# Batch 2's eight folds of w_in as float32r products of parts, with the splits moved on ScalarE and VectorE

### Which function is being tuned?

```python
def attention(q, k, v, tau):
    qn = q / (norm(q, axis=1) + 1e-06)
    kn = k / (norm(k, axis=1) + 1e-06)
    s = kn.transpose(0, 2, 1) @ qn / tau      # 256 x 256 for each batch
    a = softmax(s)                            # exp(s - max), over its sum + 1e-9
    return v @ a

def mlp(x, w_in, w_out):
    h = maximum(x @ w_in, 0)
    return h * h @ w_out

out = mlp(mlp(attention(q, k, v, tau).reshape(12160, 256), *layer1), *layer2)
```

### Which lines change?

Batch 2's folds take three float32r products for each float32 one. The probabilities' parts go to `p_parts`, which lies where `raw` lies. ScalarE rounds half a `w_raw` chunk into the first 512 columns of `wsh` at the end of the period before, and VectorE makes the rest into `wsl` (which lies where `w_raw` lies). `split_w` on ScalarE moves, for all 24 chunks, from ahead of `copy_v` to behind it, ahead of `relu21`. Batch 1's folds stay in float32.

```diff
+            p_parts = sb("p_parts", [P, 2, HALF], f32r, scope=early)
         raw = sb("raw", [P, 2, HALF])
@@ TensorE
+            def fold_by_parts(j):
+                c = j - QUADS
+                if c == 0:
+                    pe.wait_ge(probs_lo, 1)
+                pe.wait_ge(fold_taken, j)
+                pe.wait_ge(fold_lo, c + 1)
+                for ib in range(CB):
+                    ps = ps_t[:, ib * C:(ib + 1) * C]
+                    for jb in range(CB):
+                        at = slice(jb * C + ib * P, jb * C + (ib + 1) * P)
+                        hi, lo = wsh[:, c, jb * C:(jb + 1) * C], wsl[:, c, jb * C:(jb + 1) * C]
+                        nc.tensor.matmul(ps, p_parts[:, 0, at], hi, start=jb == 0, stop=False)
+                        nc.tensor.matmul(ps, p_parts[:, 0, at], lo, start=False, stop=False)
+                        mm = nc.tensor.matmul(ps, p_parts[:, 1, at], hi, start=False, stop=jb == CB - 1)
+                mm.then_inc(fold_ready, 1)
             def beside(k):
                 j = w_chunk(k)
-                if j is not None and 1 < j < 2 * QUADS:
+                if j is not None and 1 < j < QUADS:
                     fold(j)
+                if j is not None and QUADS <= j < 2 * QUADS:
+                    fold_by_parts(j)
@@ ScalarE
+            def split_probs():
+                act.wait_ge(probs_ready, 2)
+                copy(p_parts[:, 0, :], ps_t[:, :]).then_inc(probs_hi, 1)
+            def split_fold(j):
+                c = j - QUADS
+                act.wait_ge(w_loaded[c], 64)
+                act.wait_ge(p3_done, (PAIRS - 1) * QUADS + c + 1)
+                copy(wsh[:, c, 0:HALF], w_raw[:, c, 0:HALF]).then_inc(fold_hi, 1)
...
             def beside_mid(k):
...
-                j = w_chunk(k)
-                if j is not None:
-                    split_w(j)
                 if k == SOFT + 6:
-                    copy_probs(1)
+                    split_probs()
             def beside_late(k):
+                j = w_chunk(k)
+                if j is not None:
+                    split_w(j)
                 j = o_chunk(k)
...
+                j = w_chunk(k + 1)
+                if j is not None and QUADS <= j < 2 * QUADS:
+                    split_fold(j)
@@ VectorE
+            def split_probs():
+                dve.wait_ge(probs_hi, 1)
+                low(p_parts[:, 1, :], ps_t[:, :], p_parts[:, 0, :]).then_inc(probs_lo, 1)
+            def split_fold(j):
+                c = j - QUADS
+                dve.wait_ge(fold_hi, c + 1)
+                low(wsl[:, c, 0:HALF], w_raw[:, c, 0:HALF], wsh[:, c, 0:HALF]).then_inc(fold_lo, 1)
             def beside_mid(k):
...
                 if k == SOFT + 6:
                     invert_sums(1)
+                    split_probs()
             def beside_late(k):
...
                     add_raw(raw_half(k))
+                j = w_chunk(k + 1)
+                if j is not None and QUADS <= j < 2 * QUADS:
+                    split_fold(j)
```

More of the change, by code:

```diff
@@ L123, in attention_and_two_mlps @@
         p_sb, u_sb = sb("p_sb", [P, TILE]), sb("u_sb", [P, TILE])
+        with ExitStack() as early:
+            p_parts = sb("p_parts", [P, 2, HALF], f32r, scope=early)
         raw = sb("raw", [P, 2, HALF])
@@ L172, in attention_and_two_mlps @@
         fold_ready, fold_taken = sem("fold_ready"), sem("fold_taken")
+        probs_hi, probs_lo = sem("probs_hi"), sem("probs_lo")
+        fold_hi, fold_lo = sem("fold_hi"), sem("fold_lo")
         e_loaded = [sem(f"e_loaded{n}") for n in range(EARLY)]
```

### What did one profiled run look like?

One profiled execution on the slowest core, in us unless ns is written; L12 is line 12 of the kernel. 1 busy time (PEld: TensorE's weight loads), 2 busy tenths in 40 slices (PEclk: granted clock), 3 DMA queues, 4 the chain that ended last, 5 costly groups with the idle time before them and its releaser, 6 DMA issues.

```text
span 2081.9 us, 26112 instructions
## 1 busy us (share of the span) xinstructions
PE 2064.9 (99%) x9276; PEld 1724.7 (83%) x9276; DVE 1599.3 (77%) x2441; ACT 1194.8 (57%) x2059; POOL 1.7 (0%) x8
## 2 busy tenths in 40 slices
PE   8999999999999999999999999999999999999998
PEld 7788888888888888888888888888888888888887
DVE  5898888877878777777798777777777777777775
ACT  4765666555566555555566655555555555555554
POOL 0000000000000000000000000000000000000000
PEclk9999999999999999999999999999999999999999
DMA  9402021210211101101112011011011010110111
GB/s 321 117 16 71 31 80 43 58 30 11 56 45 21 31 11 41 31 11 31 46 31 85 0 41 41 1 41 40 1 41 36 5 41 10 32 41 1 40 21 20
DMA packets 223987, 86.90 MB, mean 42 GB/s; under 512 B 193488, under 2 KB 212944, under 8 KB 221296
## 3 DMA queue, kind: packets, MB, share of 16 engines
q1 hardware_dynamic: 219888, 84.73, 15.7%
q10 hardware_dynamic: 3968, 0.49, 0.2%
HBM read 60.29 MB, written 24.90 MB: 41 GB/s over the span
## 4 chain that ended last, share of the span: by engine, by line
PE 95%; DVE 3%; ACT 1%; issue 1%; DMA 0%; DVEq 0%; SPq 0%; ACTq 0%
PE bank L406 16%; PE bank L405 16%; PE bank L407 16%; PE bank L396 14%; PE bank L397 14%; PE bank L398 14%; PE bank L588 2%; PE bank L559 1%; DVE gl L884 1%; DVE g_sb L911 0%; PE bank L502 0%; PE bank L500 0%; PE bank L498 0%; PE bank L522 0%; DVE wsl L884 0%
## 5 line engine op out<-in xcount | busy, mean ns | idle before, releaser
L405 PE MATMUL bank<-gh,oh 128*128 128x512 f32 (+1 forms) x1536 | 594.9, 387 | 0.4 <-DVE gl L884 0.4
L406 PE MATMUL bank<-gl,oh 128*128 128x512 f32 (+1 forms) x1536 | 594.9, 387 | 0.0
L407 PE MATMUL bank<-gh,ol 128*128 128x512 f32 (+1 forms) x1536 | 594.8, 387 | 0.0
L396 PE MATMUL bank<-xh,wsh 128*128 128x512 f32 (+1 forms) x1344 | 525.7, 391 | 4.1 <-ACT p_sb L644 2.7
L397 PE MATMUL bank<-xl,wsh 128*128 128x512 f32 (+1 forms) x1344 | 520.8, 388 | 0.0
L398 PE MATMUL bank<-xh,wsl 128*128 128x512 f32 (+1 forms) x1344 | 520.6, 387 | 0.0
L884 DVE TENSOR_TENSOR gl<-g_sb,gh 128x512 fp32r<-128x512 f32 (+1 forms) x768 | 491.8, 679 | 3.3 <-ACT gh L644 3.2
L644 ACT ACTIVATE gh<-g_sb 128x512 fp32r<-128x512 f32 (+1 forms) x768 | 460.2, 620 | 16.8 <-DVE g_sb L911 16.7
L644 ACT ACTIVATE p_sb<-bank 128x512 f32<-128x512 f32 (+1 forms) x384 | 227.9, 593 | 333.6 <-PE bank L398 333.2
L911 DVE SCALAR_TENSOR_TENSOR g_sb<-g_sb 128x512 f32<-128x512 f32 (+1 forms) x576 | 395.5, 687 | 19.6
L405 PEld LDWEIGHTS bank<-gh,oh 128*128 128x128 f32 x1536 | 288.2, 188 | 58.8 <-DVE gl L884 1.0
(11 more groups left out here) (98 smaller groups left out, 914.9 us busy)
## 6 DMA issues: line engine op xcount, KB each, us to landing
y_mid<-xf SPq DMA_DIRECT2D x10, 1024.0 KB, 4.3
xf<-y_mid SPq DMA_DIRECT2D x10, 1024.0 KB, 5.3
out<-xf SPq DMA_DIRECT2D x160, 64.0 KB, 2.1
v_sb<-in_v SPq DMA_DIRECT2D x72, 128.0 KB, 3.2
qk<-in_q SPq DMA_DIRECT2D x12, 512.0 KB, 4.6
qk<-in_k SPq DMA_DIRECT2D x12, 512.0 KB, 5.5
w_raw<-in_moe_w_in SPq DMA_DIRECT2D x32, 128.0 KB, 3.9
o_raw<-in_moe_w_out SPq DMA_DIRECT2D x16, 256.0 KB, 5.1
```

The costliest lines, as they stand in the source:

```text
L396: nc.tensor.matmul(ps[:, 0:n], wsh[:, c, cols], ah, start=first, stop=False, skip_group_check=not first)
L405: nc.tensor.matmul(ps, oh[:, half, c, cols], gh[:, g, 0:n], start=first, stop=False)
L406: nc.tensor.matmul(ps, oh[:, half, c, cols], gl[:, g, 0:n], start=False, stop=False)
L407: return nc.tensor.matmul(ps, ol[:, half, c, cols], gh[:, g, 0:n], start=False, stop=last)
```

### What were the times without the change?

| | us |
|---|---|
| median of 3 runs | 2083.29 |
| profiled execution, its own time | 2083.72 |
| its span | 2081.9 |
| TensorE matmuls busy | 2064.9 (99%) |
| VectorE busy | 1599.3 (77%) |
| ScalarE busy | 1194.8 (57%) |
| chain that ended last, on TensorE | 95% |
| all PE rows of the folds (L559) in that chain | 1% |

### What was expected?

The prediction took TensorE to bound the kernel: -2.2 us from cheaper folds and +1.4 us from waits behind the moved and added splits gave -0.8 us, 2082.5 us, with a range of 2080.6 to 2084.6.

### Faster or slower?

The kernel needs nearly the same time, 0.23% less.

| | before | after |
|---|---|---|
| median, us | 2083.29 | 2078.39 |
| lowest to highest of 11 runs | 2082.7 to 2085.69 | 2077.92 to 2079.39 |
| span of the profiled execution, us | 2081.9 | 2076.5 |
| ratio | | 0.9977, interval 0.9969 to 0.9984 |

The kernel is 0.23% faster.

What follows compares the result with a forecast made beforehand.

Steps and rivals of the forecast that it cites:

- a loss of 1.4 us: Periods 48, 96 and 0: waits of TensorE from the moved and added splits, together about 1.4 us given back.
- A fold goes from 1.72 to 1.44 us, eight give 2.2 us: Batch 2's folds on TensorE: twelve float32r matmuls of 256 columns replace each float32 fold, saving 8 x 0.28 = 2.2 us.
- TensorE waits for nobody, so only its list or new waits count: Around batch 2's folds: TensorE issues a 512-column matmul about every 0.23 us; only a shorter list or added waits matter.
- Period 48 loses about 0.55 us: Period 48: take_y and splits put relu21 at about 608.05, 1.1 us late, and TensorE waits about 0.55 us.
- Period 96 loses about as much: Period 96: ScalarE has take_y, split_w and split_o, and the loss should be about that of period 48, 0.55 us.
- Period 0 loses about 0.3 us: Period 0, at the kernel's start: the added work was given a loss of perhaps 0.3 us.
- VectorE takes its extra split without delaying a product: VectorE, idle 1 to 2 us in a period of 12, takes its added 0.7 us without delaying a product.
- The strongest way to the other side: Split periods of both layers: late relu21 costs 0.5 us in 16 periods, giving 2089 us; slower by over 0.2%: 0.07.

### Why was the prediction wrong: a split moved out of the way of a waited-for copy was priced as a cost only?

The main cause of the measured outcome, and of the miss, is that `split_w`, which rounds a chunk of weights on ScalarE, moved behind the copy of p7's result, `copy_v`. The prediction had this move and the added splits as a loss of 1.4 us and no gain; made alone, with the folds left in float32, it took the kernel from 2083.09 to 2080.84 us, a gain of 2.25 us. In the second layer's split periods that copy had stood behind the split, which waited 1.6 us for VectorE in period 93, and TensorE waited for that copy in four periods, 1.9 us in the records. From relu21 of period 91 to that of period 97 the time fell from 62.22 to 59.85 us. With split_w put back for the second layer alone this stretch took 62.56 us and the kernel 2081.33 us; the whole change measured 2078.39 us. The cheaper folds are the second cause, nearly as large as the move's net gain, and the prediction had their size right: with split_w left in its old place everywhere they took the kernel from 2083.09 to 2081.07 us. The prediction gave a gain of over 0.2% a chance of 0.07; the gain was 0.23%.

Point by point:

- *A fold goes from 1.72 to 1.44 us, eight give 2.2 us.* Right. The new fold takes 1.43 us, and with split_w in its old place the stretch of the folds, from relu21 of period 46 to that of period 54, fell from 94.88 to 92.66 us, 2.22 us. The price came from twelve float32r matmuls of 256 columns that the kernel already had, 0.12 us apart. The Trainium skill, page "FP8 and Floating Point Precision", section "TensorE Precision Notes", states that true FP32 takes four passes through the array. An estimate from that figure, if a float32r matmul counts as one pass, is 16 passes to 12, a ratio of 1.33; the measured 1.72 to 1.43 us is a ratio of 1.20, so the trace bears out the direction and less of the size.
- *TensorE waits for nobody, so only its list or new waits count.* This is the step that failed. It is true around batch 2's folds: from 560 to 690 us TensorE has no wait before the change. But the move of split_w acts on 23 periods (not on 24: the first chunk is split ahead of period 0), and in five of them, all outside batch 2's folds, a wait was already there: over the whole span TensorE waited 2.7 us for ScalarE's p_sb in five waits, 0.8 us in period 1 and 1.9 us in periods 92 to 95. p_sb is what copy_v writes, and copy_v is what split_w was moved behind. The prediction's sum has no term for it. It is worth 0.45 us net at the start, with period 0's loss taken off, and 62.22 - 59.28 = 2.94 us in the second layer, before period 96's loss.
- *Period 48 loses about 0.55 us, as relu21, ScalarE's taking of p4's result, comes late behind the moved split.* The stretch of the folds loses 93.30 - 92.66 = 0.64 us, so size and place were right; relu21 was late, but what TensorE waited for last was VectorE's low part of the chunk that split_w rounds, 0.12 us later still, which the first layer's p1 also needs. The cost is the moved split_w's: the move alone, without fold splits, lengthened this stretch by 0.69 us, and with split_w back in periods 48 and 96 the stretch took 92.59 us.
- *Period 96 loses about as much.* Right: the stretch from relu21 of period 91 to that of period 97 took 59.85 us against 59.28 us with split_w back there, 0.57 us more, and here TensorE waits for relu21.
- *Period 0 loses about 0.3 us.* The wait came, 0.35 us for relu21, and the time from the p1 of period 0 to that of period 1 grew from 10.20 to 10.73 us, so the loss was 0.53 us. But period 1's wait of 0.80 us for p_sb went, so that the start as a whole gained 0.45 us.
- *VectorE takes its extra split without delaying a product.* Right where the folds are: with split_w in its old place the gain there is the folds' full 2.22 us.
- *The strongest way to the other side: relu21 comes late in 16 periods and costs 8 us.* It didn't happen. In period 93 relu21 had 0.67 us of idle time ahead of it after the move, with split_w and a split_x behind copy_v.

With the missing term, at its measured size, the sum would have been -2.2 for the folds, +1.1 for periods 48 and 96, -0.45 for the start and -2.94 for periods 92 to 95: -4.5 us, or 2078.8 us.

One thing stays open. With the folds in parts and the second layer's split_w ahead of copy_v, period 92 took 10.69 us where the kernel before had 10.32, and TensorE's four waits were 2.3 us instead of 1.9. VectorE's first addition of period 91 started 0.35 us later against relu21 of period 90, though the order of all work there is the same. With the folds in parts and split_w in its old place:

```profile
1045.70 0.66 DVE L926 TENSOR_TENSOR g_sb<-bank,p_sb 128x480 f32<-128x480 f32 x1 [0.48 <-DVE gl L919]
```

The idle time of 0.48 us, for which the profile has no other engine, stands at this row in all four kernels with the folds in parts, the changed one too, where TensorE doesn't wait. Both kernels with float32 folds don't have it there, but at the same addition in periods 66, 98, 115 and 149. So it goes with VectorE's list, which is longer by the added splits; no run shows what makes it.

### What carries over to other kernels?

When an instruction moves in an engine's list, price what it is moved away from as well as what it is moved in front of, and do so for every period in which it stands, not only for those that give the change its name. The view of waits over the whole span shows it: a wait of the bounding engine for a tile that the moved instruction used to hold up is a gain. The best place for such a split may differ by period: here it is ahead of the copy where the copy still ends before TensorE needs it (periods 48 and 96, 2077.61 us against 2078.39 us for the whole change, in two sessions), and behind it where it doesn't (periods 92 to 95).

### What did the runs show of the hardware?

Waits of the bounding engine cost more than their recorded idle time. The four waits of periods 92 to 95 are 1.9 us in the records, but the stretch from period 91 to 97 shrank by 2.48 us with split_w's move alone, although that kernel has a new wait of 0.3 us in the records behind period 96's relu21; in the changed kernel that wait cost 0.57 us between starts. At the wait before 1074.56 the matmuls start 1073.59, 1074.56 and 1074.88 us, so that the gaps are 0.97 and 0.32 us where 0.22 us is usual: 0.85 us lost, of which 0.59 is recorded as idle. Of the rest, 0.16 us is the last matmul before the wait, which is counted as busy for its full 0.38 us, and 0.10 us is the longer gap behind the first one after it.
